# A routed expert layer and dense MLP: the state rows leave the sorted order and are stored by batch from two hardware queues

## What was changed

The sequence rows alone are sorted by expert, into supertiles 0 to 7. The state rows keep their own order and form supertile 8. For the sort, the per-expert counts of the sequence rows alone are needed beside the counts of all rows: `counts_mask` gets one more column block, copied from the block at XTILES, and the rank matmuls get 8 more output columns. The words of the state tiles are copied straight into `sorted_words` by one plain transfer, and 32 instead of 34 scatters fill `by_expert`. One iota with a constant takes the place of the four that made the state rows' output indices. The wait ahead of the first dense gather covers two more slot tiles (`reach`, 13 instead of 11). At the end, each 128-row result tile of supertile 8 is stored as four plain transfers of 32 rows, one for each batch: `res[0]` from the SyncE queue, `res[1]` from the ScalarE queue. SyncE waits for all eight, and GpSimd's two last indirect stores are gone.

```diff
-    by_expert = nc.dram_tensor("by_expert", [TILES * P, 3], I32, kind="Internal").ap()
+    by_expert = nc.dram_tensor("by_expert", [XTILES * P, 3], I32, kind="Internal").ap()
-        counts_mask = sb("counts_mask", [P, chunk_rows, TILES + 1, E], BF16)
+        counts_mask = sb("counts_mask", [P, chunk_rows, TILES + 2, E], BF16)
...
@@ block.sync, at its end
+            def store_last(t):
+
+                sp.wait_ge((res_act, res_dve)[t % 2], 2 * B + t // 2 + 1)
+                for b in range(4 * t, 4 * t + 4):
+                    sp.dma_start(out[b * (S + NS) + S:(b + 1) * (S + NS), :], res[t][b % 4 * NS:(b % 4 + 1) * NS, :])                      .then_inc(out_last, 16)
+
+            store_last(0)
+            sp.wait_ge(out_last, 16 * B)
...
@@ block.gpsimd
-            for i in range(P // NS):
-                pool.wait_ge(rows_made, 1 + i)
-                pool.iota(out_row[i * NS:(i + 1) * NS, XTILES:TILES], [[P // NS * (S + NS), TILES - XTILES]],
-                          base=S + i * (S + NS), channel_multiplier=1).then_inc(rows_made, 1)
-            pool.wait_ge(rows_made, 1 + P // NS)
+            pool.iota(out_row[:, XTILES:TILES], [[0, TILES - XTILES]], base=0, channel_multiplier=0).then_inc(rows_made, 1)
+            pool.wait_ge(rows_made, 2)
...
+                pool.wait_ge(consts, 12 + c)
+                pool.tensor_copy(counts_mask[:, c, TILES + 1], counts_mask[:, c, XTILES]).then_inc(x_mask_made, 1)
...
-            for t in range(TILES):
+            pool.dma_start(sorted_words[:, XTILES:], token_words[:, XTILES:]).then_inc(words_in, 16)
+            for t in range(XTILES):
                 pool.indirect_dma_start(by_expert, bass.IndirectOffsetOnAxis(ap=sorted_at[:, t:t + 1], axis=0),
                                         token_words[:, t], None).then_inc(words_stored, 16)
-            pool.wait_ge(words_stored, 16 * TILES)
-            pool.dma_start(sorted_words[:], by_expert.rearrange("(t p) c -> p t c", p=P)).then_inc(words_in, 16)
+            pool.wait_ge(words_stored, 16 * XTILES)
+            pool.dma_start(sorted_words[:, 0:XTILES], by_expert.rearrange("(t p) c -> p t c", p=P)).then_inc(words_in, 16)
...
-            reach = TPB + E - 1
+            reach = TPB + TILES - XTILES + E - 1
...
-            pool.wait_ge(words_in, 16)
+            pool.wait_ge(words_in, 32)
...
-            store_out(B, TILES - XTILES)
             for t in range(TPB):
-                pool.wait_ge(out_stored[t], 16 * (B + (1 if t < TILES - XTILES else 0)))
+                pool.wait_ge(out_stored[t], 16 * B)
@@ block.tensor, routing
-            pe.wait_ge(consts, 11 + chunk_rows)
+            pe.wait_ge(x_mask_made, chunk_rows)
...
-                mm = pe.matmul(PS[:, 3, 0:(TILES + 1) * E], r_cnt_bf[0:n, c],
+                mm = pe.matmul(PS[:, 3, 0:(TILES + 2) * E], r_cnt_bf[0:n, c],
@@ block.scalar, at its end
+            act.wait_ge(res_dve, 2 * B + 1)
+            for b in range(4, B):
+                act.dma_start(out[b * (S + NS) + S:(b + 1) * (S + NS), :], res[1][b % 4 * NS:(b % 4 + 1) * NS, :])\
+                   .then_inc(out_last, 16)
@@ block.vector, routing
-            counts = PS[:, 3, TILES * E:(TILES + 1) * E]
+            counts = PS[:, 3, (TILES + 1) * E:(TILES + 2) * E]
```

More of the change, by code:

```diff
@@ L265, in program @@
         yg_scaled = sem("yg_scaled")
+        x_mask_made, out_last = sem("x_mask_made"), sem("out_last")
         rows_made, tokens_sorted = sem("rows_made"), sem("tokens_sorted")
@@ L416, in _ @@
                       channel_multiplier=1).then_inc(rows_made, 1)
-            for i in range(P // NS):
-                pool.wait_ge(rows_made, 1 + i)
-                pool.iota(out_row[i * NS:(i + 1) * NS, XTILES:TILES], [[P // NS * (S + NS), TILES - XTILES]],
-                          base=S + i * (S + NS), channel_multiplier=1).then_inc(rows_made, 1)
-            pool.wait_ge(rows_made, 1 + P // NS)
+            pool.iota(out_row[:, XTILES:TILES], [[0, TILES - XTILES]], base=0, channel_multiplier=0).then_inc(rows_made, 1)
+            pool.wait_ge(rows_made, 2)
             pool.wait_ge(mask_filled, chunk_rows)
             for c in range(chunk_rows):
-                pool.affine_select(out=counts_mask[:, c], in_=counts_mask[:, c], compare_op=ALU.is_gt,
+                pool.affine_select(out=counts_mask[:, c, 0:TILES + 1], in_=counts_mask[:, c, 0:TILES + 1], compare_op=ALU.is_gt,
                                    fill=0.0, base=-P * c, pattern=[[E, TILES + 1], [1, E]],
                                    channel_multiplier=-1).then_inc(consts, 1)
+                pool.wait_ge(consts, 12 + c)
+                pool.tensor_copy(counts_mask[:, c, TILES + 1], counts_mask[:, c, XTILES]).then_inc(x_mask_made, 1)
             def lo_part(slot, c, whole):
@@ L1085, in _ @@
             for c in range(chunk_rows):
-                dve.tensor_copy(counts_mask[:, c], sel_col[:].unsqueeze(1).to_broadcast((P, TILES + 1, E)))\
+                dve.tensor_copy(counts_mask[:, c, 0:TILES + 1], sel_col[:].unsqueeze(1).to_broadcast((P, TILES + 1, E)))\
                     .then_inc(mask_filled, 1)
```

## The program it belongs to

```python
# x (8,8,512,64), state (8,8,32,64): softmax reads both ways
attn_out = np.concatenate([xread, sread], axis=2)      # B,H,S+Ns,D
x = attn_out.transpose(0, 2, 1, 3).reshape(B * S, H * D)   # 4352 x 512
# routed layer: E = 8 experts, F = 1024
expert_idx = np.argmax(logits, axis=1)
for e in range(E):
    mask = expert_idx == e
    h = np.maximum(x[mask] @ w1[e], 0.0)
    out[mask] = gate_w[mask, None] * (h @ w2[e])
# dense layer: d_ff = 2048
h = x @ w_in
g = h * np.clip(h + 3.0, 0.0, 6.0) / 6.0
return g @ w_out
```

## The kernel as it stood

| | |
|---|---|
| median of 3 runs | 1407.19 us (1405.66 to 1408.29) |
| profiled execution, its own time | 1405.97 us |
| span of the profile | 1404.2 us |
| PE (TensorE matmul) busy | 1331.6 us, 95% |
| DVE (VectorE) / ACT (ScalarE) busy | 543.1 us, 39% / 301.9 us, 21% |
| POOL (GpSimd) busy | 422.9 us, 30% |
| mean granted TensorE clock | 0.982 |
| indirect stores to the output | 34, 0.973 us of GpSimd each |

### One profiled run, no edit

The page is one execution under the profiler, slowest core; times in us unless marked ns, Lnnn a source line. Parts: engine busy times, 40 slices in busy tenths (PEclk is TensorE's granted clock), DMA queues, the critical chain, the costliest instruction groups (busy, mean ns, idle before and its releaser), DMA issues. The chain is left out here.

```text
span 1404.2 us, 20554 instructions
## 1 busy us (share of the span) xinstructions
PE 1331.6 (95%) x6719; PEld 1091.4 (78%) x6720; DVE 543.1 (39%) x990; ACT 301.9 (21%) x627; POOL 422.9 (30%) x348
## 2 busy tenths in 40 slices
PE   6883999999999999979999999999999999999996
PEld 4662788888888888858878888788787887878886
DVE  6885222212222221244444444444444344443343
ACT  4772212222221222231111111111111111111111
POOL 3330774666883427674020010200202002010010
PEclk9995999999999999989999999999999999999999
DMA  7991778724553334441010010100101001000000
GB/s 243 336 311 40 233 225 283 202 57 149 181 183 119 105 105 141 151 157 46 0 60 1 1 60 0 60 0 0 60 0 54 6 0 60 0 30 15 1 31 15
DMA packets 72926, 130.59 MB, mean 93 GB/s; under 512 B 11488, under 2 KB 32032, under 8 KB 72896
## 3 DMA queue, kind: packets, MB, share of 16 engines
q1 hardware_dynamic: 49168, 72.14, 15.8%
q0 software_dynamic: 12208, 37.08, 8.5%
q10 hardware_dynamic: 11520, 20.98, 4.8%
HBM read 91.25 MB, written 38.85 MB: 93 GB/s over the span
## 5 line engine op out<-in xcount | busy, mean ns | idle before, releaser
L845 PE MATMUL PS<-weights,operands 128*128 128x512 f32 x1632 | 396.9, 391 | 2.9 <-DVE operands L1327 2.9
L831 PE MATMUL PS<-operands,weights 128*128 128x512 f32 (+1 forms) x1728 | 395.9, 379 | 0.0
L831 PEld LDWEIGHTS PS<-operands,weights 128*128 128x128 f32 x1728 | 315.3, 189 | 61.8
L845 PEld LDWEIGHTS PS<-weights,operands 128*128 128x128 f32 x1632 | 303.5, 188 | 68.4 <-DVE operands L1327 3.6
L523 POOL DMA_INDIRECT out<-work,sorted_words x34 | 33.4, 983 | 679.1 <-ACT work L1043 671.4
L1037 ACT ACTIVATE operands<-work 128x512 fp32r<-128x512 f32 (+1 forms) x144 | 87.7, 609 | 635.7 <-DVE work L1321 635.7
L1319 DVE TENSOR_SCALAR work<-PS 128x512 f32<-128x512 f32 (+1 forms) x144 | 95.3, 662 | 313.8 <-PE PS L831 313.8
L708 PE MATMUL PS<-weights,operands 128*128 x888 | 212.3, 395 | 1.1 <-DVE operands L1281 1.1
L739 PE MATMUL PS<-weights,operands 128*128 x888 | 212.1, 394 | 0.8 <-DVE operands L1292 0.8
L708 PEld LDWEIGHTS PS<-weights,operands 128*128 128x128 f32 x888 | 164.0, 188 | 34.8 <-issue 1.3
L739 PEld LDWEIGHTS PS<-weights,operands 128*128 128x128 f32 x888 | 164.0, 188 | 34.3 <-issue 1.0
(11 more groups left out here) (163 smaller groups left out, 795.0 us busy)
## 6 DMA issues: line engine op xcount, KB each, us to landing
raw_weights<-in_w SPq DMA_DIRECT2D x24, 512.0 KB, 3.6
work<-in_w SPq DMA_DIRECT2D x24, 512.0 KB, 3.4
y_slots<-work ACTq DMA_DIRECT2D x41, 256.0 KB, 2.2
x_slots<-work SPq DMA_DIRECT2D x39, 256.0 KB, 3.7
work<-x_slots ACTq DMA_DIRECT2D x39, 256.0 KB, 2.9
work<-in_xT SPq DMA_DIRECT2D x16, 512.0 KB, 4.4
work<-in_x SPq DMA_DIRECT2D x16, 512.0 KB, 5.0
raw_weights<-in_w POOLq DMA_DIRECT2D x16, 512.0 KB, 5.2
```

The costliest lines, as they stand in the source:

```text
L831: mm = pe.matmul(PS[:, up_bank(s, f), 0:n], W[:, c0:c0 + P], y[k][:, 0:n], start=(k == 0 and y is yTh and w == W1H), stop=(k == KD - 1 and ...
L845: mm = pe.matmul(PS[:, 4 + t, :], g[f % 2][:, t * P:(t + 1) * P], W[:, c0:c0 + DM], start=(f == 0 and g is gh and w == W2H), stop=(f == 15 ...
```

## Forecast, written ahead of the run

TensorE is busy 95% of the span and loses no expert or dense matmul, so only the end and GpSimd's routing could matter. Routing 0, landing 0.4, winding down -1.5 sum to about -1.1 us: 1406.1 us, range 1403.0 to 1408.4.

## Measured

About level: a run takes 0.42% less time than it did.

The kernel after takes 1401.33 us (median of 6 runs, 1400.65 to 1401.98) against 1407.26 us before (median of 6 runs, 1405.66 to 1408.29). The ratio is 0.9958, with a 95% interval of 0.9945 to 0.9971: 5.9 us faster. The span of the profile goes from 1404.2 to 1399.9 us.

A forecast was written before the change was run, and what follows sets the result against it.

The forecast's parts named there:

- GpSimd has slack near 300 us: Near 297 us, two scatters fewer free about 2.5 us; GpSimd later idles up to 30.2 us at once, so counted 0.
- the routing changes count as 0: In routing, mask copies, fewer iotas and 8 more columns come to tenths of a microsecond; counted 0.
- The landing of the last store: At the end, four ScalarE stores land at 1398.3 to 1399.0, or some 0.5 us sooner, against 1398.0 before; 0.4 us summed.
- The 6.2 us from the last landing to the span's end: After the last scatter is home at 1398.0, the ending up to 1404.2 was expected mostly unchanged.
- GpSimd's winding down: At the end, if GpSimd winds down longer than other engines after its last transfer, part is now hidden: estimated 1.5 us.
- The way to a slower time: At the end, small stores landing 5.2 us after issue, at 1401.5, 3.5 us later, give 1410.7 us; slower had chance 0.06.

## Looking back

### Why the prediction was wrong

The prediction said 1406.1 us, with a range from 1403.0 to 1408.4 us, and gave 0.76 to a change within 0.2% and 0.18 to a faster kernel. The time was 1401.33 us, 5.9 us (0.42%) faster. The main cause: GpSimd ends its part of the program with a drain of 5.5 to 5.7 us, and no engine gets past the program's end before it is over. In the kernel before it could begin only when GpSimd had waited for the last two scatters, at 1398.3 us, so that it ended the program at 1404.0. With the last stores on the queues of SyncE and ScalarE, GpSimd is through at 1354.5 us, and its drain ends at 1360.1 us, 36 us before the last result copy does. With one more wait put into that kernel, so that GpSimd too stays until the plain stores have landed, the whole gain was gone: 1406.19 us. In the table, "last copy" is the end of VectorE's last result copy, and the end of the program is the span less that.

| kernel | last copy | span | end of the program | measured against before |
|---|---|---|---|---|
| before | 1394.55 | 1404.2 | 9.65 us | |
| after | 1396.26 | 1399.9 | 3.64 us | 0.9958, -5.9 us |
| after, the two scatters by GpSimd put back | 1394.24 | 1403.9 | 9.66 us | 0.9998 |
| after, GpSimd also waits for the plain stores | 1394.58 | 1403.9 | 9.32 us | 0.9996 |
| before, SyncE waits for the scatters, not GpSimd | 1396.69 | 1404.4 | 7.71 us | 0.9987 (0.9977 to 0.9996), -1.8 us |

The end of the program explains each time: 3.64 - 9.65 = -6.0 us for the change, 7.71 - 9.65 = -1.9 us where the drain only started earlier, because GpSimd no longer waited for the landing. The span shrank by just 4.3 us in the profiles because the last copy moved by 1.7 us. That offset isn't the change's: the kernel with nothing changed but the waits at its very end had it too (1396.69), and the two others that kept the new order didn't (1394.24 and 1394.58). In all five profiles the last copy ends 1288.6 to 1289.1 us after the last reads of the attention stage start, so the offset arises before those reads; why that stage takes a little longer in some profiles, no run shows.

Point by point:

- GpSimd has slack near 300 us, and the routing changes count as 0: right. With the last stores as scatters again and the new order and routing kept, the time was that of before, ratio 0.9998 (0.9988 to 1.0008).
- The landing of the last store shifts by -0.2 to +1.0 us, 0.4 in the sum: a little dear. Counted from the last copy, it was at about 3.5 us before (1398.1) and 3.2 us after (1399.5), -0.3 us. The four stores of ScalarE were issued in 1.88 us, 0.47 us each, within the 0.35 to 0.56 us taken; they landed in 1.8 us where 2.7 us had been put.
- The 6.2 us from the last landing to the span's end are "mostly unchanged", with 1.5 us put on GpSimd's winding down: this is the step that failed. It named the mechanism as a mere possibility and mis-sized it; the drain was 5.7 of the 6.2 us, and all of it went off the path. From the last landing to the span's end it takes 0.4 us now where it took 6.1 us (1398.1 to 1404.2), so the term is -5.7 us in place of -1.5, and -0.3 - 5.7 = -6.0 us is what the end of the program shows. No experiment was needed to know the size: the drain, 5710 ns from 1398.3, stood in the trace of the kernel before, among the instructions of the line that closes the program. The prediction left 6.2 us, four times its own stake, as a remainder without a name.
- The way to a slower time, stores that land 5.2 us after issue as the small loads of the attention stage do: it didn't come. The stores took 1.8 us, with nothing else moving. The loads had run beside others, on DMA engines that were 0.98 busy; that this made them slower no run tests.

The Trainium skill's page "VectorE: DVE Perf Modes", section "The DRAIN you can't avoid", says that the drains of preamble and postamble are about 12 ns constant on all five engines. Those in this trace carry lines of the kernel's own file, so they may be of another kind. At the program's start they come near the page's figure on four engines (7 to 10 ns) and not on GpSimd (169 ns); at its end only SyncE's does, in the kernel after (7 ns), and GpSimd's takes 5548 ns. The measurement decides: a drain is to be looked up in the trace.

### What to carry to other kernels

Follow the time from the last landing to the span's end to an instruction before calling it fixed: look at each engine's closing drain and when it starts. Where GpSimd's drain is as long as here and GpSimd holds the last transfers, or is the one that waits for them, move plain transfers and the wait to SyncE or ScalarE, so that GpSimd reaches its drain some 6 us before the others are done. Where the last transfer must be indirect, let another engine wait for its landing, which was worth 1.8 us here (0.6 to 3.2).

### What the runs showed of the hardware

- GpSimd's closing drain took 5548 ns in both kernels whose output ended on the hardware queues (one at 1354.5 us, one at 1398.1 us, over 40 us after GpSimd's last transfer), and 5710 to 5712 ns in both that ended with a scatter GpSimd waited for. GpSimd's drain at the start of the program took 169 ns. What it does in the 5.5 us, and what in the program makes it so long, no run shows.
- A transfer of GpSimd still in flight when the drain begins adds nothing to it if it lands within the drain's own time: with the landing waited for by SyncE alone, the drain was over 5.76 us after the last scatter instruction ended, and the landing at 1400.3 us added no time. A later landing wasn't tried.
- Four plain stores of 64 KB on each of two hardware queues, with nothing else moving, were issued in 0.44 to 0.47 us each and landed in 1.8 us; the scatters of 128 rows landed in 2.7 us.
- The profile's chain of work that ended last can miss such an end. For the kernel before it held one piece, the scatter issued at 1395.30 us, and nothing of the 8 us behind it.
